# Another order of rounding, exponentials, products and banks, and turnings of the identity on TensorE, in a fused attention, mixing and gated MLP kernel

## The edit

In the first pair's second part ScalarE rounds k ahead of q, and the engines that use them wait for the counts that belong to this order. In the last group of the attention, ScalarE copies the output and the turned probabilities between the exponentials of tile 46 and those of tile 47. The spatial product goes to the third and fourth PSUM tensor and the last product to the first; the spatial product's wait is now for `s_hv_sb`, and the wait for `s_hg_used` stands ahead of the last product. In a chunk the products of the first two row tiles with d = 0 to 2 come first, then those with d = 3. TensorE turns the identity matrix 16 times once it is made, 3 times ahead of the first turning of probabilities and 2 times behind it, into a bank that nobody reads then.

```diff
@@ -485,7 +485,7 @@
                 pool.tensor_tensor(th_lo[:, c, :], th_raw[:, c, :], th_hi[:, c, :].bitcast(F32),
                                    ALU.subtract).then_inc(s_th_w, 1)
 
-            pool.wait_ge(s_first_hi, 4)
+            pool.wait_ge(s_first_hi, 3)
             pool.tensor_tensor(k_lo[0][:, FIRST_K[1]], k_raw[:, FIRST_K[1]], k_hi[0][:, FIRST_K[1]].bitcast(F32),
                                ALU.subtract).then_inc(s_first_k, 1)
             v_steps(0, 0)
@@ -629,8 +629,11 @@
             act.dma_start(lims_i[:, 2:4], window.partition_broadcast(P)).then_inc(s_lims, 16)
             for part, (q_cols, k_cols) in enumerate(zip(FIRST_Q, FIRST_K)):
                 act.wait_ge(s_qk_first[part], 32)
+                if part:
+                    act.activation(k_hi[0][:, k_cols], k_raw[:, k_cols], ACT.Copy).then_inc(s_first_hi, 1)
                 act.activation(q_hi[0][:, q_cols], q_raw[:, q_cols], ACT.Copy, scale=SCALE).then_inc(s_first_hi, 1)
-                act.activation(k_hi[0][:, k_cols], k_raw[:, k_cols], ACT.Copy).then_inc(s_first_hi, 1)
+                if not part:
+                    act.activation(k_hi[0][:, k_cols], k_raw[:, k_cols], ACT.Copy).then_inc(s_first_hi, 1)
             exps(0)
             exps(1)
             copy_pt(0)
@@ -641,8 +644,12 @@
                 group(g)
             act.wait_ge(s_general, 2)
             by_general = act.value_load(general[0:1, 0:1])
-            for g in range(GROUPS - 2, GROUPS):
-                group(g)
+            group(GROUPS - 2)
+            exps(ALL - 2)
+            copy_o(UNITS - 2)
+            copy_pt(ALL - 4)
+            copy_pt(ALL - 3)
+            exps(ALL - 1)
             copy_x(UNITS - 3)
             total(UNITS - 1)
             act.wait_ge(s_split, 5 * (2 * PAIRS - 1))
@@ -838,7 +845,7 @@
             def first_low_q(part):
 
                 cols = FIRST_Q[part]
-                dve.wait_ge(s_first_hi, 2 * part + 1)
+                dve.wait_ge(s_first_hi, 4 if part else 1)
                 dve.scalar_tensor_tensor(q_lo[0][:, cols], q_raw[:, cols], SCALE, q_hi[0][:, cols].bitcast(F32), ALU.mult,
                                          ALU.subtract).then_inc(s_first_lo, 1)
 
@@ -1144,7 +1151,7 @@
             with dve.Fori(0, FC) as n:
                 for b in range(2):
                     dve.wait_ge(s_vs[b], n + 1)
-                    dve.tensor_tensor(mixed[b][:, :, :], banks[b][:, :, 0:HALFSEQ],
+                    dve.tensor_tensor(mixed[b][:, :, :], banks[2 + b][:, :, 0:HALFSEQ],
                                       b_row[:, :].rearrange("p (h t) -> p h t", h=2), ALU.add).then_inc(s_mixed, 1)
                     dve.wait_ge(s_mixed, 2 * n + b + 1)
                     part = (slice(None), bass.ds(n, 1), slice(b * SEQ, (b + 1) * SEQ))
@@ -1155,7 +1162,7 @@
                 for b in range(2):
                     dve.wait_ge(s_o[b], n + 1)
                     wait_later(dve, s_out[b], 16 * n)
-                    dve.tensor_copy(o_sb[b][:, :], banks[2][:, b, :]).then_inc(s_osb[b], 1)
+                    dve.tensor_copy(o_sb[b][:, :], banks[0][:, b, :]).then_inc(s_osb[b], 1)
 
             result(0)
             with dve.Fori(1, GT // 2) as n:
@@ -1264,10 +1271,18 @@
                     turn_x((g - 5) // 2)
 
             pe.wait_ge(s_ident, 2)
+            def keep_busy(count):
+
+                for _ in range(count):
+                    pe.transpose(tr_ps[:, 0:P], ident[:, :], ident[:, :])
+
+            keep_busy(16)
             pe.wait_ge(s_clear, 3)
             scores(0)
             scores(1)
+            keep_busy(3)
             turn_probs(0)
+            keep_busy(2)
             scores(2)
             turn_probs(1)
             scores(3)
@@ -1377,13 +1392,14 @@
                 pe.wait_ge(s_u, TURNS)
                 wait_later(pe, s_hg_used, FC * n)
                 pe.wait_ge(s_in_lo, KC)
-                for t in range(VT):
-                    for d in range(KC):
-                        pe.wait_ge(s_x2l, KC * n + d + 1)
-                        rows = slice(t * P, (t + 1) * P)
-                        mm = product(banks[2 + t // 2][:, t % 2, :], x2h[:, d, rows], x2l[:, d, rows],
-                                     in_hi[:, d, HALF:DFF], in_lo[:, d, HALF:DFF], d == 0, d == KC - 1)
-                    mm.then_inc(s_hv, 1)
+                early = [(t, d) for t in range(2) for d in range(KC - 1)] + [(t, KC - 1) for t in range(2)]
+                for t, d in early + [(t, d) for t in range(2, VT) for d in range(KC)]:
+                    pe.wait_ge(s_x2l, KC * n + d + 1)
+                    rows = slice(t * P, (t + 1) * P)
+                    mm = product(banks[2 + t // 2][:, t % 2, :], x2h[:, d, rows], x2l[:, d, rows],
+                                 in_hi[:, d, HALF:DFF], in_lo[:, d, HALF:DFF], d == 0, d == KC - 1)
+                    if d == KC - 1:
+                        mm.then_inc(s_hv, 1)
                 for c in range(FC):
                     for d in range(KC):
                         part = slice(c * P, (c + 1) * P)
@@ -1395,7 +1411,7 @@
             with pe.Fori(1, NCHUNK) as n:
                 chunk(n)
 
-            pe.wait_ge(s_hg_used, FC * NCHUNK)
+            pe.wait_ge(s_hv_sb, VT * NCHUNK)
             pe.wait_ge(s_splo, TILES)
 
             def spatial_block(n):
@@ -1405,7 +1421,7 @@
                     for s in range(TILES):
                         for g in range(2):
                             cols = slice(g * HALFSEQ, (g + 1) * HALFSEQ)
-                            mm = product(banks[b][:, g, 0:HALFSEQ], vh[b][:, s, :], vl[b][:, s, :], sp_hi[:, s, cols],
+                            mm = product(banks[2 + b][:, g, 0:HALFSEQ], vh[b][:, s, :], vl[b][:, s, :], sp_hi[:, s, cols],
                                          sp_lo[:, s, cols], s == 0, s == TILES - 1)
                     mm.then_inc(s_vs[b], 1)
 
@@ -1414,13 +1430,14 @@
                 spatial_block(n)
 
 
+            pe.wait_ge(s_hg_used, FC * NCHUNK)
             pe.wait_ge(s_wo_w, 2)
             def result(n):
                 for b in range(2):
                     pe.wait_ge(s_gl[b], n + 1)
                     wait_later(pe, s_osb[b], n)
                     for c in range(FC):
-                        mm = product(banks[2][:, b, :], gh[b][:, c, :], gl[b][:, c, :], wo_hi[:, c, :], wo_lo[:, c, :],
+                        mm = product(banks[0][:, b, :], gh[b][:, c, :], gl[b][:, c, :], wo_hi[:, c, :], wo_lo[:, c, :],
                                      c == 0, c == FC - 1)
                     mm.then_inc(s_o[b], 1)
```

## The computation

```python
# 1: attention with 4 sinks and a window of 128
scores = where(is_sink | in_window, q @ k.T / sqrt(64), -1e9)
a = exp(scores - max(scores)); a = a / (sum(a) + 1e-9); x = a @ v
# 2: mixing
theta = x @ w_theta
y = einsum('ts,bsd->btd', w_tok_r, x * cos(theta)) + einsum('ts,bsd->btd', w_tok_i, x * sin(theta))
u = x + y
x = u + maximum(u @ w_ch, 0)
# 3: gated MLP
h = maximum(x @ w_in, 0); u, v = h[..., :512], h[..., 512:]
v_n = (v - mean(v)) / sqrt(var(v) + 1e-6)
v_s = einsum('ts,bsd->btd', w_spatial, v_n) + b_spatial[None, :, None]
out = (u * v_s) @ w_out
```

## Baseline

| what | before |
|---|---|
| time, median of 3 runs | 420.25 us |
| the profiled execution's own time | 420.01 us |
| its span | 418.2 us |
| TensorE matmuls, busy | 404.5 us (97%) |
| VectorE, ScalarE, GpSimd, busy | 214.9, 173.6, 188.5 us |
| first matmul starts | 6.09 us |
| identity matrix finished by GpSimd | 1.20 + 0.29 us |
| TensorE busy in 0 to 10 us | 2.86 us |
| TensorE busy in 10 to 15 and 15 to 20 us | 4.84 and 4.61 us |
| TensorE busy in 242.90 to 245.30 us (2.40 us, first chunk, round its last x2l) | 2.26 us |
| TensorE busy in 330.50 to 333.00 us (2.50 us, round the start of the spatial product) | 1.81 us |
| granted TensorE clock, every stretch | 1.00 |

### Profiler output for the unedited kernel

The page is one execution under the profiler, slowest core; times in us unless marked ns, Lnnn a source line. Parts: engine busy times, 40 slices in busy tenths (PEclk is TensorE's granted clock), DMA queues, the critical chain, the costliest instruction groups (busy, mean ns, idle before and its releaser), DMA issues.

```text
span 418.2 us, 6948 instructions
## 1 busy us (share of the span) xinstructions
PE 404.5 (97%) x2616; PEld 358.8 (86%) x2616; DVE 214.9 (51%) x432; ACT 173.6 (42%) x440; POOL 188.5 (45%) x135
## 2 busy tenths in 40 slices
PE   3999999989999999999999999999999999999996
PEld 2788888878888999999999878878878799999885
DVE  6677778766779964313317473174163023323221
ACT  3777878785685443313310153252232201101220
POOL 3958989994004679677442000000000665333442
PEclk9999999999999999999999999999999999999999
DMA  7667554100001100230000700000020000000222
GB/s 240 229 188 278 193 201 154 45 2 2 6 0 39 64 2 0 79 123 2 0 2 0 264 2 1 2 0 0 0 79 22 2 0 2 0 0 4 97 100 100
DMA packets 9986, 26.35 MB, mean 63 GB/s; under 512 B 1248, under 2 KB 2528, under 8 KB 9952
## 3 DMA queue, kind: packets, MB, share of 16 engines
q1 hardware_dynamic: 8592, 21.71, 15.0%
q0 software_dynamic: 1072, 4.19, 2.9%
q10 hardware_dynamic: 288, 0.00, 0.0%
HBM read 22.76 MB, written 3.15 MB: 62 GB/s over the span
## 4 chain that ended last, share of the span: by engine, by line
PE 89%; POOL 4%; DVE 2%; issue 1%; ACT 1%; DMA 1%; SPq 0%; DVEq 0%; POOLq 0%
PE ps L1169 25%; PE ps L1171 25%; PE ps L1170 24%; PE ps L1224 6%; PE ps L1191 3%; PE ps L1201 3%; POOL v_d L477 1%; PE ps L1239 1%; PE ps L1232 1%; DMA k_raw<-in_k_t 1%; POOL k_lo L462 1%; PE ps L1203 1%; POOL q_lo L464 1%; DVE x2l L1087 1%; DVE x L1084 1%
## 5 line engine op out<-in xcount | busy, mean ns | idle before, releaser
L1169 PE MATMUL ps<-tok_hi,zl 128*128 128x384 f32 x192 | 64.2, 334 | 0.0
L1171 PE MATMUL ps<-tok_hi,zh 128*128 128x384 f32 x192 | 64.1, 334 | 0.0
L1170 PE MATMUL ps<-tok_lo,zh 128*128 128x384 f32 x192 | 64.1, 334 | 0.0
L573 ACT ACTIVATE probs<-ps,neg_max 128x132 f32<-128x132 f32 (+1 forms) x96 | 35.8, 388 | 15.6 <-DVE neg_max L884 14.4
L1061 DVE TENSOR_TENSOR x_t<-ps,x_t 128x768 f32<-128x768 f32 x16 | 15.3, 956 | 49.6 <-PE ps L1171 49.5
L546 POOL DMA_DIRECT2D wo_raw<-in_moe_w_out x1 | 0.8, 791 | 86.0 <-PE ps L1171 86.0
L541 POOL TENSOR_TENSOR vl<-vn_sb,vh 128x768 fp32r<-128x768 f32 x8 | 19.6, 2445 | 37.2 <-ACT vh L763 37.2
L1169 PEld LDWEIGHTS ps<-tok_hi,zl 128*128 128x128 f32 x192 | 36.0, 188 | 0.3 <-issue 0.2
L1170 PEld LDWEIGHTS ps<-tok_lo,zh 128*128 128x128 f32 x192 | 36.0, 188 | 0.0
L1171 PEld LDWEIGHTS ps<-tok_hi,zh 128*128 128x128 f32 x192 | 36.0, 188 | 0.0
L514 POOL TENSOR_TENSOR zl<-cos_sb,zh 128x768 fp32r<-128x768 f32 x8 | 17.8, 2222 | 34.4 <-ACT zh L714 34.4
(11 more groups left out here) (141 smaller groups left out, 1098.0 us busy)
## 6 DMA issues: line engine op xcount, KB each, us to landing
tok_raw<-in_w_tok SPq DMA_DIRECT2D x6, 768.0 KB, 6.9
v_raw<-in_v_p SPq DMA_DIRECT2D x8, 384.0 KB, 2.9
out<-o_sb SPq DMA_DIRECT2D x12, 256.0 KB, 2.0
k_raw<-in_k_t SPq DMA_DIRECT2D x7, 394.0 KB, 4.1
q_raw<-in_q_t SPq DMA_DIRECT2D x7, 384.0 KB, 3.2
sp_raw<-in_w_sp SPq DMA_DIRECT2D x3, 768.0 KB, 6.3
in_raw<-in_moe_w_in POOLq DMA_DIRECT2D x1, 2048.0 KB, 8.3
th_raw<-in_moe_w_theta SPq DMA_DIRECT2D x1, 1024.0 KB, 8.6
```

The lines of the kernel that those rows point to most:

```text
L573: act.activation(probs[m % 4][:, cols, h], s_ps[m % 2][:, h, cols], ACT.Exp, bias=neg_max[:, m % 2, h:h + 1], accum_out=sums[:, m % GT, h: ...
L1169: pe.matmul(dst, w_lo, m_hi, start=first, stop=False)
L1170: pe.matmul(dst, w_hi, m_lo, start=False, stop=False)
L1171: return pe.matmul(dst, w_hi, m_hi, start=False, stop=last)
```

## Expected

TensorE was taken to bound the kernel, with 404.5 of 418.2 us matmuls, so gains come only where it waits. Terms 0.5 + 0.3 + 0.3 + 0.7 = 1.8 us gave 418.5 us, range 417.4 to 419.8.

## Measured

Change in run time: -0.40%.

| what | after |
|---|---|
| time, median of 7 runs | 418.51 us (417.98 to 419.45) |
| the kernel before beside it, median of 7 runs | 420.52 us (419.51 to 420.87) |
| ratio | 0.9960, 95% interval 0.9946 to 0.9974 |
| the profiled execution's own time, and its span | 418.93 us, 417.1 us |
| first matmul, first scores | 1.54 us, 5.82 us |

What follows compares the result with a forecast made beforehand.

Steps and rivals of the forecast that it cites:

- Spatial product: At the spatial product, TensorE's wait for gate_t goes, as other banks are written and vl is long ready: 0.7 us.
- Chunks: In each of three chunks TensorE idles some 0.14 us for the last x2l; products ahead cover 0.1 each: 0.3 us.
- Opening: Before the steady attention, k_hi going first frees GpSimd's k_lo earlier, 0.5 us; scores coming sooner shorten a probs wait, 0.3 us.
- a wait for probs: Ahead of 17.95 us in the opening, TensorE's wait for probs goes since the scores behind it come sooner: 0.3 us.
- the 16 turnings should make TensorE quick from the start: In the opening, 16 turnings fit before the first scores at 6.09 us and should make the slow early matmuls quick.
- End of the attention: At the attention's end p_t comes some 0.6 us earlier, but later x_t and xth give it back: 0 us.
- The strongest way to the other side: TensorE, quick early, idles between 7 and 17 us, turns slow, pays some 3 us, ending at 421.5; slower overall: 0.05.

## Afterwards

### Why the prediction was right

The time, 418.5 us, came out as forecast, and so did the sign; but its terms for the chunks and for the opening were wrong and cancelled: the chunks gave 1.0 us more than forecast, and the opening and the end of the attention together 1.0 us less. That the sum came out is luck.

The main cause of the 2.0 us is that two waits of TensorE late in the kernel are gone: one in each chunk, for the last x2l (the low part of its input), and one at the spatial product, for gate_t. With the new order of the chunks' products alone the kernel took 419.08 us beside 420.20, with the other banks for the spatial and the last product alone 419.43; in the traces, from the first token product on, they save 1.28 and 0.95 us, together the 2.22 us that the whole change saves there.

- Spatial product: the wait for gate_t was to go, 0.7 us. Right: with the other banks alone 0.8 us by time and 0.95 in the trace, as the start of the product moved from 1.07 us behind the last gate product to 0.23.
- Chunks: 0.1 us in each of three, 0.3 in all. This step failed in its size: with the new order alone it measured 1.1 us by time, 1.28 in the trace. The term was read as span less busy time (2.40 - 2.26 us), and a matmul's record reaches 0.16 us into the wait behind it. The starts, 0.53 us apart where 0.23 is the pace, and 0.33 for the next, had it: 0.4 us a chunk.
- Opening: 0.5 us from k ahead of q and 0.3 us from a wait for probs. The 0.5 us came where GpSimd bounds: without turnings the second pair's scores started at 16.57 us in place of 17.05, just behind GpSimd, and that kernel took 417.61 us. The 0.3 us did not: the wait fell there only from 0.35 to 0.19 us. The step that failed is that the 16 turnings should make TensorE quick from the start. In the kernel after's trace the matmuls stayed slow until about 17 us and the second pair's scores came at 17.31, so TensorE and not GpSimd bounded them; in two others with these turnings the clock rose by 5 us, but was at half from about 8 to 15 us, after waits of TensorE. In those the scores of the second pair still came at 16.50 and 16.45 us. With all the turnings the median is 0.9 us higher (417.61 us without, 418.51 with), and of the 0.8 us nothing is left in it; in the traces the loss lies partly in the opening and partly at the theta product.
- End of the attention: the earlier p_t (the turned probabilities) was to be given back at the theta product, as ScalarE's x_t and xth come later, so 0. The size was right: with ScalarE's old order there the kernel took 418.06 us, not measurably different from 418.51. The reason was not. ScalarE's xth did start later behind the product with p_t (1.41 us in place of 0.70), but once GpSimd's tok_lo was held back until VectorE's first two xtl were made, TensorE waited for neither, its wait for p_t stayed at 0.5 us, and the kernel took 417.57 us, 0.9 less. What bounds that place is VectorE's xtl beside tok_lo, 2.28 us in place of 0.65.
- The strongest way to the other side, the clock falling again while TensorE waits for GpSimd and VectorE, did occur, in 17 of 40 executions with the 16 turnings. The 3 us feared did not come: in the two traces that have it the clock fell at about 8 us and was back at about 15, before the steady part at 17, and such executions of the kernel after were not slower (median 418.33 us, the others 418.89).

The opening and the end of the attention were to give 0.8 us, the chunks and the spatial product 1.0. By the medians it was about -0.2 (2.0 us in all less the 2.2 from the token products on) and 2.2; in the kernel after's traced execution the first was -1.1. What stays open: with the opening's changes alone the kernel took 421.08 us beside 420.20, a loss of 0.9 us, more than the 0.2 that the whole leaves for it, and no trace shows its slowest executions.

### What to carry to other kernels

Read a short wait of TensorE from the starts of its matmuls against their pace, not from busy time, which showed 0.14 us of the 0.40 lost in each chunk. Work put in to keep TensorE's clock up is itself in the queue: here turnings were still running when the next real product was ready, and the clock that the first of them had won was at half again from 8 to 15 us; nothing was won. Where VectorE has a product's last operand to make, look at what GpSimd does in the same microsecond; one wait on GpSimd took 0.9 us off. And a trace of one execution can hold a chance meeting of two engines: compare several before a difference is put down to the change.

### What the runs showed of the hardware

- The matmuls' change to the quick rate comes at another moment in each trace: about 10.1 us (GpSimd's tok_lo held), 14.5 (other banks alone), 15.6 (before), 16.4 (the chunks' order alone) and 17.2 us (after). The granted clock reads 1.00 in these stretches all the same, while products of one shape take 0.59 and then 0.39 us; in this part of a trace the durations tell the rate, not that column.
- Turnings alone can raise the clock: the kernel with only the 16 had done nothing else on TensorE before its quick first scores (0.33 us in place of 0.48). The Trainium skill's "TensorE: Matmul & The Clock Gate", section "Part 4: PE-mode transpose", says that the full clock does not engage for transpose mode; these turnings are the kernel's `pe.transpose` of an fp32 identity, listed in the trace as MATMUL, and here the measurement decides: the scores behind them were quick.
- One subtraction on VectorE took 0.65 us alone and 2.28 us beside one on GpSimd that had started 0.1 us earlier, and in five traces it ended 0.55 to 0.57 us behind that one, whenever it had started. Whether the two met changed with the kernel and the execution, as GpSimd's place there hangs on when k_raw lands (its split of the last pair began at 73.42 us before and 74.80 after, each time behind that load).
